# Linear attention and two MLPs on one core: two transfers a step instead of four, output kept in SBUF, another order of products, g_ln applied in the split

**Trace summary.** The page is one execution under the profiler, slowest core; times in us unless marked ns, Lnnn a source line. Parts: engine busy times, 40 slices in busy tenths (PEclk is TensorE's granted clock), DMA queues, the critical chain, the costliest instruction groups (busy, mean ns, idle before and its releaser), DMA issues.

```text
span 864.6 us, 12575 instructions
## 1 busy us (share of the span) xinstructions
PE 839.2 (97%) x4850; PEld 695.1 (80%) x4850; DVE 575.7 (67%) x842; ACT 417.4 (48%) x673; POOL 406.1 (47%) x450
## 2 busy tenths in 40 slices
PE   7988899999999999999999999979999999999998
PEld 5977688888888888888888888858878888888886
DVE  2587577776735465676455564896887777777773
ACT  3676565655435555544455554543333333333322
POOL 3668567575006666530267570695244444444200
PEclk9999999999999999999999999989999999999999
DMA  9999411013103011050201003502111111111001
GB/s 353 404 362 358 153 30 45 25 49 122 50 0 98 25 38 36 25 171 1 73 25 50 25 25 98 170 26 73 45 54 45 41 50 50 50 50 49 16 22 49
DMA packets 49643, 74.10 MB, mean 86 GB/s; under 512 B 3248, under 2 KB 23984, under 8 KB 49328
## 3 DMA queue, kind: packets, MB, share of 16 engines
q1 hardware_dynamic: 48864, 72.43, 24.8%
q10 hardware_dynamic: 720, 0.86, 0.3%
HBM read 56.50 MB, written 16.78 MB: 85 GB/s over the span
## 4 chain that ended last, share of the span: by engine, by line
PE 83%; DVE 8%; ACT 3%; DMA 3%; issue 2%; SPq 1%; POOL 0%; ACTq 0%; DVEq 0%
PE ps L674 9%; PE ps L678 9%; PE ps L675 9%; PE ps L627 8%; PE ps L629 8%; PE ps L628 8%; PE ps L775 5%; PE ps L777 5%; PE ps L776 5%; PE ps L686 4%; PE ps L688 4%; PE ps L687 4%; PE ps L761 2%; PE ps L604 2%; DMA v<-units_dram 2%; PE ps L579 2%
## 5 line engine op out<-in xcount | busy, mean ns | idle before, releaser
L486 POOL TENSOR_TENSOR u_lo<-u_raw,u_hi 128x256 fp32r<-128x256 f32 x168 | 147.9, 913 | 195.5 <-ACT u_hi L1103 195.5
L678 PE MATMUL ps<-g_lo,wd_hi 128*128 128x512 f32 x384 | 149.5, 389 | 2.0 <-DVE g_lo L887 2.0
L675 PE MATMUL ps<-g_hi,wd_lo 128*128 128x512 f32 x384 | 149.4, 389 | 0.0
L674 PE MATMUL ps<-g_hi,wd_hi 128*128 128x512 f32 x384 | 149.4, 389 | 0.0
L627 PE MATMUL ps<-x_hi,u_hi 128*128 128x512 f32 x336 | 131.4, 391 | 3.8 <-ACT p L1159 2.7
L628 PE MATMUL ps<-x_hi,u_lo 128*128 128x512 f32 x336 | 130.8, 389 | 0.0
L629 PE MATMUL ps<-x_lo,u_hi 128*128 128x512 f32 x336 | 130.7, 389 | 0.0
L481 POOL TENSOR_TENSOR u_raw<-u_raw 128x256 f32<-128x256 f32 x96 | 88.5, 922 | 14.3 <-DMA u_raw<-w_dram 8.1
L678 PEld LDWEIGHTS ps<-g_lo,wd_hi 128*128 128x128 f32 x384 | 72.1, 188 | 17.5 <-DVE g_lo L887 2.4
L675 PEld LDWEIGHTS ps<-g_hi,wd_lo 128*128 128x128 f32 x384 | 72.1, 188 | 15.0
L674 PEld LDWEIGHTS ps<-g_hi,wd_hi 128*128 128x128 f32 x384 | 72.1, 188 | 14.8
(11 more groups left out here) (87 smaller groups left out, 1522.7 us busy)
## 6 DMA issues: line engine op xcount, KB each, us to landing
u_raw<-w_dram SPq DMA_DIRECT2D x24, 512.0 KB, 3.7
k<-units_dram SPq DMA_DIRECT2D x12, 512.0 KB, 9.5
q<-units_dram SPq DMA_DIRECT2D x12, 512.0 KB, 8.2
v<-units_dram SPq DMA_DIRECT2D x12, 512.0 KB, 8.7
x_between<-x SPq DMA_DIRECT2D x24, 256.0 KB, 2.7
x_raw<-x_between SPq DMA_DIRECT2D x12, 512.0 KB, 3.6
out_dram<-y_sb SPq DMA_DIRECT2D x24, 256.0 KB, 2.0
kn<-units_dram SPq DMA_DIRECT2D x10, 512.0 KB, 9.1
```

The costliest lines, as they stand in the source:

```text
L486: nc.gpsimd.tensor_tensor(u_lo[n % 2][:, o, :], u_raw[n % 2][:, o, :], u_hi[n % 2][:, o, :].bitcast(f32), ALU.subtract).then_inc(ul_done, 1)
L674: nc.tensor.matmul(ps[:, bank + m, :], hi, g_hi[:, no % 3, :], start=(f == 0), stop=False)
L675: nc.tensor.matmul(ps[:, bank + m, :], lo, g_hi[:, no % 3, :], start=False, stop=False)
L678: last = nc.tensor.matmul(ps[:, bank + m, :], hi, g_lo[:, no % 3, :], start=False, stop=(f == NF1 - 1))
```

**Old kernel.**

| what | before |
|---|---|
| time, median of 3 | 867.68 us |
| profiled execution, its time | 866.43 us |
| profiled execution, its span | 864.6 us |
| TensorE (PE) busy | 839.2 us, 97% |
| VectorE (DVE) busy | 575.7 us, 67% |
| ScalarE (ACT) busy | 417.4 us, 48% |
| GpSimd (POOL) busy | 406.1 us, 47% |
| v, k, q, kn of one step, from issue to landing (512 KB each) | 8.7, 9.5, 8.2, 9.1 us |
| granted clock of TensorE, mean | 0.994 |

**Reference program.**

```python
for t in range(S):                       # attention
    state = gamma * state + outer(k[t], v[t])
    y[t] = scale * q[t] @ state
...
h = x @ w_in                             # first MLP
g = where(h > 0, h, exp(min(h, 0)) - 1)
x = g @ w_out
...
h = x @ w_in2                            # second MLP
solu = h * softmax(h)
ln = (solu - mean) / sqrt(var + 1e-6) * g_ln
out = ln @ w_out2
```

**Patch.** In the attention, q and k of a step come in one transfer of 1 MB and kn and v in another (v alone where no kn is needed); both wait until the values of the step three earlier are done. The tables `mask0` and `q_decay` are loaded from the same queue between them. The output of steps 4 to 11 stays in eight buffers of its own, placed where later weights and `g` go, and is stored after all loads; the waits for the stores move to what reuses the buffers. ScalarE starts with a dummy activation. The products of a unit are run in the order 1-6-2-7-5-4-3 instead of 1-6-2-5-7-4-3, and the splits of the down weights begin in unit 1. `x2[0]` moves to the upper part of `x_hi`'s space, and the sums and splits of x start a tile earlier. `g_ln` is applied to the second down weights by ScalarE and VectorE in the split itself; GpSimd had scaled them before it.

```diff
-        B11, B21, T3, B22, T1, T2, T4 = range(7)
+        B11, B21, T3, B22, T4, T1, T2 = range(7)
...
-              for h, at in enumerate((XH_AT, STASH_AT + 12 * K2))]
+              for h, at in enumerate((XH_AT + 6 * K2, STASH_AT + 12 * K2))]
...
+        qk_sb = [two_chunks(f"qk{s}", STASH_AT + 8192 * s) for s in range(SLOTS)]
+        kv_sb = [two_chunks(f"kv{s}", STASH_AT + 8192 * 3 if s == 0 else WLO_AT + 8192 * (1 + s)) for s in range(SLOTS)]
...
+        y_at = [GH_AT, GH_AT + 4096, GH_AT + 8192, WLO_AT + 2 * K2, WLO_AT + 4 * K2, WLO_AT + 6 * K2,
+                WHI_AT + 2 * K2, WHI_AT + 4 * K2]
...
-        LEFT = [A11, S2, A12, S1, S3, A22, S4]
-        RIGHT = [B11, T2, B21, T1, T3, T4, B22]
+        LEFT = [A11, S2, A12, S3, S1, A22, S4]
+        RIGHT = [B11, T2, B21, T3, T1, T4, B22]
...
                 if s >= SLOTS:
-                    sp.wait_ge(scores_done, 2 * (s - SLOTS + 1))
-                sp.dma_start(k_sb[slot], part(1)).then_inc(k_in[slot], 16)
-                if s >= SLOTS:
 
                     sp.wait_ge(att_done, s - SLOTS + 1)
-                sp.dma_start(q_sb[slot], part(0)).then_inc(q_in[slot], 16)
-                sp.dma_start(v_sb[slot], part(3)).then_inc(v_in[slot], 16)
+                sp.dma_start(qk_sb[slot], part(0, 1024)).then_inc(qk_in[slot], 16)
+                if s == 0:
+                    sp.dma_start(mask0[:, :, :].rearrange("p h t -> p (h t)"),
+                                 tables[:, T_MASK0:T_MASK0 + H * C]).then_inc(mask0_in, 16)
                 if s % NC < NC - 1:
-                    sp.dma_start(kn_sb[slot], part(2)).then_inc(kn_in[slot], 16)
+                    sp.dma_start(kv_sb[slot], part(1024, 2048)).then_inc(kv_in[slot], 16)
+                else:
+
+                    sp.dma_start(v_sb[slot], part(1536, 2048)).then_inc(kv_in[slot], 16)
+                if s == 0:
+                    sp.dma_start(q_decay[:, :], tables[:, T_QDEC:T_QDEC + HH * C]).then_inc(q_decay_in, 16)
...
             for s in range(SLOTS, NS):
                 load_step(s)
-                if s - SLOTS >= CB:
-                    store_x(s - SLOTS)
             load_u(1)
-            for f in range(2, 8):
-                load_wd(f)
-            for s in range(NS - SLOTS, NS):
+            for s in range(CB, NS):
                 store_x(s)
-            sp.dma_start(gln_sb[:, :], g_ln).then_inc(gln_in, 16)
-            sp.dma_start(ident[:, :], tables[:, T_IDENT:T_IDENT + P]).then_inc(gln_in, 16)
-            sp.wait_ge(att_done, NS)
-            for f in range(8, NF1):
+            for s in range(CB + 3, CB + 6):
+                sp.wait_ge(x_stored[s], 32)
+            for f in range(2, NF1):
                 load_wd(f)
...
-                up(n, P2, X, A12, B21, False)
+                up(n, M2, X, A12, B21, False)
+                pe.wait_ge(h_summed, sums(n, U2))
+                up(n, M7, Y, S3, T3, False)
                 if i > 0:
                     pe.wait_ge(h_summed, sums(n - 1, H12))
-                up(n, P5, W, S1, T1, True)
-                pe.wait_ge(h_summed, sums(n, U2))
-                up(n, P7, Y, S3, T3, False)
+                up(n, M5, W, S1, T1, True)
                 between()
...
-            def w4_split_lo(k):
-                dve.wait_ge(w4_hi, k + 1)
-                part = slice(2 * k, 2 * k + 2)
-                nc.vector.tensor_tensor(wd_lo[:, part, :], wd_raw[:, part, :], wd_hi[:, part, :].bitcast(f32),
-                                        ALU.subtract).then_inc(w4_lo, 1)
+            def w4_split_lo(f):
+                dve.wait_ge(w4_hi, f + 1)
+                nc.vector.scalar_tensor_tensor(out=wd_lo[:, f, :], in0=wd_raw[:, f, :], scalar=gln_sb[:, f:f + 1],
+                                               in1=wd_hi[:, f, :].bitcast(f32), op0=ALU.mult, op1=ALU.subtract)\
+                    .then_inc(w4_lo, 1)
...
-                    if 4 <= f < 8:
-                        sum_x(blk + 1, f - 4)
-                    if 7 <= f < 14:
+                    if f in (3, 4, 5, 7):
+                        sum_x(blk + 1, (3, 4, 5, 7).index(f))
+                    if f == 6:
+                        split_x_lo(blk + 1, 0)
+                    if 8 <= f < 14:
                         split_x_lo(blk + 1, f - 7)
...
+            act.wait_ge(consts_set, 1)
+            nc.scalar.activation(stats[0][:, 0:1], minus_half[:, :], ACT.Copy)
...
-            for s in range(NS - SLOTS, NS):
-                act.wait_ge(x_stored[s % SLOTS], 32 * stores(s))
...
-                    if 6 <= f < 13:
+                    if f == 5:
+                        split_x_hi(blk + 1, 0)
+                    if 7 <= f < 13:
                         split_x_hi(blk + 1, f - 6)
...
-                        if f == 13:
-                            split_x2_hi(1)
                         if 11 <= f < 15:
-                            w4_split_hi(f - 11)
+                            w4_split_hi(2 * (f - 11))
+                            w4_split_hi(2 * (f - 11) + 1)
+            split_x2_hi(1)
```

More of the change, by code:

```diff
@@ L125, in build @@
         x2 = [place(f"x2_{h}", KD * TB, f32, at)[:, :].rearrange("p (k t) -> p k t", k=KD)
-              for h, at in enumerate((XH_AT, STASH_AT + 12 * K2))]
+              for h, at in enumerate((XH_AT + 6 * K2, STASH_AT + 12 * K2))]
         def two_chunks(name, at):
[L131 to L136, removed]
+            return place(name, 2048, f32, at)[:, :].rearrange("p (n c) -> p n c", n=2)
+        qk_sb = [two_chunks(f"qk{s}", STASH_AT + 8192 * s) for s in range(SLOTS)]
+        kv_sb = [two_chunks(f"kv{s}", STASH_AT + 8192 * 3 if s == 0 else WLO_AT + 8192 * (1 + s)) for s in range(SLOTS)]
+        q_sb, k_sb = ([x[:, :, 512 * i:512 * i + 512] for x in qk_sb] for i in range(2))
+        kn_sb, v_sb = ([x[:, :, 512 * i:512 * i + 512] for x in kv_sb] for i in range(2))
         A = [place(f"A{s}", 2 * H * C, f32, WHI_AT + 8 * K2 + 8192 * s)[:, :].rearrange("p (n h t) -> p n h t", n=2, h=H)
@@ L140, in build @@
         causal = place("causal", C, f32, E_AT + 2 * K2)
-        y_out_sb = [place(f"y_att{s}", 1024, f32, GH_AT + 4096 * s)[:, :].rearrange("p (n c) -> p n c", n=2)
-                    for s in range(SLOTS)]
+        y_at = [GH_AT, GH_AT + 4096, GH_AT + 8192, WLO_AT + 2 * K2, WLO_AT + 4 * K2, WLO_AT + 6 * K2,
+                WHI_AT + 2 * K2, WHI_AT + 4 * K2]
+        y_out_sb = {CB + s: place(f"y_att{s}", 1024, f32, at)[:, :].rearrange("p (n c) -> p n c", n=2)
+                    for s, at in enumerate(y_at)}
         state = place("state", 2 * 512, f32, P1_AT)[:, :].rearrange("p (s n h c) -> p s n h c", s=2, n=2, h=HH)
@@ L182, in loads @@
             return s // SLOTS + 1
-        def kn_loads(s):
-            return len([z for z in range(s + 1) if z % SLOTS == s % SLOTS and z % NC < NC - 1])
         def kvs(s):
@@ L194, in decays @@
             return s - s // NC
-        def stores(s):
-            return (s - CB) // SLOTS + 1
         def up_bank(blk):
@@ L217, in build @@
         consts_set = sem("consts_set")
[L218 to L221, removed]
+        qk_in = [sem(f"qk_in{s}") for s in range(SLOTS)]
+        kv_in = [sem(f"kv_in{s}") for s in range(SLOTS)]
         q_decay_in = sem("q_decay_in")
@@ L236, in build @@
         state_done = sem("state_done")
-        x_stored = [sem(f"x_stored{s}") for s in range(SLOTS)]
+        x_stored = {s: sem(f"x_stored{s}") for s in range(CB, NS)}
         x_raw_in = sem("x_raw_in")
@@ L287, in build @@
         P1, P6, P2, P5, P7, P4, P3 = range(1, 8)
+        M1, M6, M2, M7, M5, M4, M3 = range(1, 8)
         U2, U3, H22, H21, H12 = range(1, 6)
         G11, G22, G21, G12 = range(1, 5)
-        LEFT = [A11, S2, A12, S1, S3, A22, S4]
-        RIGHT = [B11, T2, B21, T1, T3, T4, B22]
+        LEFT = [A11, S2, A12, S3, S1, A22, S4]
+        RIGHT = [B11, T2, B21, T3, T1, T4, B22]
         SUMS = [T1, T3, T2, T4]
@@ L322, in load_step, with part @@
                 slot, (n, _) = s % SLOTS, step_chunks(s)
-                def part(i):
-                    return units[n:n + NC + 1:NC, :, 512 * i:512 * (i + 1)].rearrange("t p c -> p t c")
-                if s >= SLOTS:
-                    sp.wait_ge(scores_done, 2 * (s - SLOTS + 1))
-                sp.dma_start(k_sb[slot], part(1)).then_inc(k_in[slot], 16)
+                def part(a, b):
+                    return units[n:n + NC + 1:NC, :, a:b].rearrange("t p c -> p t c")
                 if s >= SLOTS:
                     sp.wait_ge(att_done, s - SLOTS + 1)
-                sp.dma_start(q_sb[slot], part(0)).then_inc(q_in[slot], 16)
-                sp.dma_start(v_sb[slot], part(3)).then_inc(v_in[slot], 16)
+                sp.dma_start(qk_sb[slot], part(0, 1024)).then_inc(qk_in[slot], 16)
+                if s == 0:
+                    sp.dma_start(mask0[:, :, :].rearrange("p h t -> p (h t)"),
+                                 tables[:, T_MASK0:T_MASK0 + H * C]).then_inc(mask0_in, 16)
                 if s % NC < NC - 1:
```

(79 more changed lines are left out.)

32 lines of the change are left out of this document (11 added, 21 removed).

**Effect.** The edit saved 1.5% of the run time.

The changed kernel takes 854.88 us (median of 4 runs, 853.24 to 856.89) against 867.78 us before (4 runs): the ratio is 0.9854, 95% interval 0.9822 to 0.9886, or 12.9 us less. The profiled execution has a span of 854.6 us against 864.6 us, so the two traces account for 10.0 us of it.

What follows compares the result with a forecast made beforehand. The prediction took TensorE to bound the kernel, busy 839 of 864.6 us, so only its waits could pay. Terms 1.3 + 2 + 3 + 7.5 = 13.8 us, less about 1 us for later waits, gave 855.0 us, range 850 to 861.

Steps and rivals of the forecast that it cites:

- the one for the attention: Attention: hiding ScalarE's table load ahead of the first decay of v gives 1.3 us, storing after all loads 2 us.
- the one for the clock behind the waits: Change to the second MLP: clock of 0.94 loses about 3.7 us in 62; 2.5 us of it expected back.
- that term: Change to the second MLP: of 5.8 us waiting for x_lo and g_lo 5 come back, plus 2.5 of the clock's.
- 1 us taken off the whole: Whole kernel: some of the 13.8 us gained turns into waits further on, about 1 us.
- The first units: First blocks: ScalarE copies product 1 without waiting for the last stores, and product 5 hides the sum behind product 7: 3 us.
- the share given to the order of the products: First blocks: product 5 now hides the sum behind product 7; part of the 3 us, with no size of its own.
- The step for its end: Near the attention's end: values wait 2.3 us for v, queued behind output stores; storing after all loads gives 2 us.
- The step for the dummy activation: Attention: 1.28 us of ScalarE ahead of the first decay of v, apparently a table load, comes off the chain: 1.3 us.
- The feared loss: Each of 24 units: product 7 waits 0.7 us after product 6, 17 us lost, time 871 us; slower given 0.02.

**Why the prediction was right, and which of its terms were not.**

855 us was forecast and 854.88 us measured. The total is better than its terms: the one for the attention named a wait at the wrong place and counted a lead that did not reach the end, and the one for the clock behind the waits was more than twice too large.

**The main cause.** The largest part of the gain is where the first MLP hands over to the second: the same 60 matmuls take 17.32 us instead of 22.56 us, 5.24 of the 10.0 us by which the two spans differ. VectorE had been full there (33.29 of 34.42 us) and TensorE had waited 2.0 us for g_lo and 3.8 us for x_lo. With only the scaling by g_ln put back on GpSimd the wait for x_lo is 4.5 us again, VectorE's seven subtractions take 1919 instead of 1524 ns each, the stretch takes 20.91 us, and the kernel 860.05 us (2.8 us of that trace lie in the attention, which this does not touch). With only x2's place and the schedule of the sums and splits put back the stretch takes 19.74 us and the kernel 857.66 us. The scaling is the larger part of the cause, the place and the schedule the smaller one; alone they are worth 3.6 and 2.4 us of the stretch, and they overlap, as the sum is more than 5.24. The forecast named both. A third move acts there and was not put back alone: ScalarE's second split of x2, ahead of which it stood idle for 9.52 us, now comes behind the last splits of g and of the weights instead of ahead of them. Its share is open.

A subtraction of 128x1024 on VectorE takes 1.22 us while GpSimd stands still, 1.75 us when it starts while GpSimd runs a sum or subtraction of 128x256, and 2.91 us when it starts while GpSimd runs a scaling of 128x1024. The Trainium skill, "GPSIMD Engine Reference", section 8 (Key points), says that GpSimd shares its SBUF interfaces with VectorE and that instructions of VectorE with two SBUF inputs contend for them; the trace agrees, as the subtractions have two such inputs.

**The size of that term.** 7.5 us were forecast there, 5 of waits and 2.5 of the clock, with 1 us taken off the whole for waits further on. 5.2 us came, some 4.0 of waits and 1.0 of the clock. The waits of 3.8 and 2.0 us went, and one of 1.8 us for the copy of the first product came to light behind them: on ScalarE this copy stands behind the second split of x2, before the change and after it, and the split waits for GpSimd's sums. Together with the 1 us taken off, this part was right. With the split behind the copy (and without the dummy activation, which acts elsewhere) that wait was gone, one of 1.1 us for VectorE's sum took its place, and the stretch took 15.00 us. The clock term failed. It was read as 3.7 us lost from a mean granted clock of 0.94 over 62 us, but from 577.3 to 578.6 us the clock was at half while TensorE stood waiting and lost nothing by it; 12 matmuls 0.44 us apart instead of 0.23 us cost 2.5 us. After the change 8 such matmuls still stand behind the wait of 1.8 us (granted clock 0.57 in 572.0 to 576.0 us) and cost 1.5 us. In two of the other traces the clock did not fall there at all.

**The first units.** 3 us were forecast and 3.1 us measured. The first wait for the copy of product 1, 2.0 us, is gone because ScalarE no longer waits there for the stores of the attention's output. With these waits alone put back, the first 60 matmuls took 19.05 instead of 13.99 us and the kernel 858.85 us. That is more than the change had to win, since the stores now end later (at 88.4 us in that run): storing last pays only together with buffers for which ScalarE need not wait. Of the 3 us the share given to the order of the products was small and is smaller in the runs: with the old order alone the kernel took 855.47 us, and the traces differ by 0.25 us in block 0 and 0.65 us in all.

**The attention.** 3.3 us were forecast and 1.8 us are in the two traces; in three runs that leave this part of the code as changed it ended 0.3 to 1.0 us earlier still, and in a fourth 2.8 us later. The step for its end used a real row at the wrong place: the wait of 2.3 us for v is at 13.44 us, ahead of the first update of the state, where the table load of 1.28 us is part of it, so it was counted in two terms. The wait that did go at the end is another one, 1.7 us ahead of the scores of step 11 (79.65 us), whose loads stood behind stores. It was gone also with four small transfers a step, as long as the stores stayed behind all loads. The step for the dummy activation, which was to give 1.3 us, failed: TensorE gains 1.1 us at the start (scores of step 1 at 16.81 instead of 17.91 us), but the transfers were full already in the kernel before (403 GB/s in 10 to 30 us, at a busy share of 1.05 of the DMA engines), the decay of step 3's v waits for its transfer until 29.36 us against 28.70 us before, and the scores of step 4 start at 35.80 against 35.65 us before: the lead is gone. With the dummy activation left out the attention ended at 82.94 us, no later than with it (82.83 to 83.80 us in four traces). The Trainium skill, "ScalarE: Activation LUTs", section "What ACT_TABLE_LOAD costs", gives about 1283 ns for the load; the traces agree with 1.28 us. It is the worth of hiding it that was overrated, as far as single traces tell.

**The feared loss.** That product 7 would wait in each unit for the sum after product 6, for 17 us in all, did not come: between the 61st and the 2101st matmul of the MLPs TensorE takes 464.04 us after against 464.28 us before, so the six matmuls of 0.23 us between products 6 and 7 are enough for the copy and the sum.

**What the traces do not hold.** They differ by 10.0 us and the medians by 12.9 us, whose interval reaches from 9.9 to 15.4 us. The profiled executions are one from the upper half after the change (856.43 us; the four are 853.24, 853.34, 856.43 and 856.89) and one below the median before it (866.43 us). Some of the scatter is visible: the attention of the same code ended between 82.83 and 83.80 us in four traces and at 86.59 us in a fifth, where a load came later and the clock fell behind the wait for it, and behind the wait of 1.8 us at the second MLP the clock fell in some traces and not in others. That the forecast met the median within 0.2 us is therefore luck; its terms sum to 13.8 us, or 12.8 with the 1 us taken off, where the traces show 10.

**What to carry to other kernels.**

Where VectorE is full and TensorE waits for it, look at what GpSimd does at that moment: taking elementwise work away from GpSimd shortened VectorE's own operations here (1524 instead of 1919 ns for the same subtraction) and was worth more than moving the operations to earlier tiles, 3.6 against 2.4 us of the stretch. A lead of 1.1 us won at the start of the attention, which is fed by full transfers, did not arrive at its end, while stores put behind the last loads, with buffers that nothing soon reuses, took a wait of 1.7 us out in every trace. When a wait goes, ask what stands next in the order of each engine that feeds the place: here it was a copy behind a split that waits for a third engine, and it took back 1.8 of 5.8 us. And a mean clock below 1 over a stretch says less than it seems: count the matmuls that really ran at the lower level.

**What had not been expected of the hardware.**

Which of the two engines starts first decides who is held up. In four traces of the stretch into the second MLP (the kernel before, the changed one, and those with the scaling or with x2's place put back) VectorE runs 49 operations of 128x1024. All 29 that started while an operation of GpSimd ran took 1.74 us or more, four of them 2.91 us, each behind a scaling. The 20 that started alone or ahead of GpSimd's took 1.21 or 1.22 us, and there GpSimd's own operation could be the longer one, as the 1.71 us at 564.55 us for a sum that takes 0.74 us where nothing runs beside it.

A wait of TensorE can cost more than its length. In the run with ScalarE waiting for the stores, a gap of 3.4 us in the first units was followed by some 8 matmuls 0.43 us apart instead of 0.23, and then the clock did not fall at the second MLP, where a gap of 1.8 us left the matmuls at full pace. In the changed kernel the same gap of 1.8 us was followed by about 8 such matmuls. The clock also fell in the attention in two runs, behind a wait of 1.9 us (with four transfers a step) and behind one of 2.9 us (with the scaling on GpSimd again), where the changed kernel had waits of 0.8 and 1.4 us and kept it. Gaps alone don't tell whether the clock falls behind them. And pieces of 4 KB instead of 2 KB moved 418 against 403 to 406 GB/s in 10 to 30 us, with 43659 instead of 49643 packets in the whole execution, but 387 against 385 to 389 GB/s over 10 to 60 us.
